# Attention and two MLPs on one core: all gate sums made first, and one TensorE loop written out

### What does this kernel compute?

```python
# attention: q, k, v (4, 8, 576, 64), f (4, 8, 576)
scores = (q @ k^T) / sqrt(64)
cum    = cumsum(log(clip(f, 1e-4, 1)), axis=-1)      # the gate sums, one row per head
scores = where(causal, -1e9, scores + cum[..., :, None] - cum[..., None, :])
attn   = softmax(scores);  x = (attn @ v), heads side by side -> (2304, 512)
# first MLP: 512 -> 2048 -> 512
h = x @ w_in;  x = max(0.01 * h, h) @ w_out
# second MLP: 512 -> 1024 -> 512
h = x @ w_in2;  s = h * softmax(h);  x = layernorm(s) * g_ln @ w_out2
```

### What was edited?

The separate path of the first head's gate row is gone. The gates of all heads are clipped, logged, scaled and summed on 32 partitions at the start. TensorE spreads row 0 of the sums to 128 partitions by two products with a matrix whose first row is one, and ScalarE copies the two halves to `dec[0]`. The first head's split is made in two column parts, and the high part of head 1's q moves from GpSimd to ScalarE. The order of SyncE's loads changes. In the first MLP, TensorE's loop over chunks 1 to 4 is written out; ScalarE's and VectorE's loops stay.

```diff
 @block.sync
-sp.dma_start(first_gate[:], f[0:1, :].to_broadcast([P, S])).then_inc(first_gate_dma, 16)
+sp.dma_start(gate[:], f).then_inc(gate_dma, 16)
 load_qk(0, 0, True)
-sp.dma_start(gate[:], f).then_inc(gate_dma, 16)
 sp.dma_start(ident[:], ident_in).then_inc(const_dma, 16)
 load_qk(0, 1, True)
-for hh in range(2):
-    load_v(0, hh, True)
-load_qk(1, 0, False)
 sp.wait_ge(gate_step, 4)
 sp.dma_start(cum_dram, gate_cum[:]).then_inc(gate_dma, 16)
+load_v(0, 0, True)
 sp.wait_ge(gate_dma, 32)
 load_decay(0, 1, True)
+load_v(0, 1, True)
+load_qk(1, 0, False)

 @block.gpsimd
-    nc.gpsimd.tensor_scalar(q_hl[hh][:, 0:S], ...).then_inc(qk_hi, 1)
+    if not first:
+        nc.gpsimd.tensor_scalar(q_hl[hh][:, 0:S], ...).then_inc(qk_hi, 1)
...
-nc.gpsimd.tensor_scalar(k_hh[0][:], qk_raw[0][:, 1, :], ...).then_inc(first_hi, 1)
+for c0, c1 in FIRST_COLS:                  # ((0, 2 * P), (2 * P, S))
+    nc.gpsimd.tensor_scalar(k_hh[0][:, c0:c1], qk_raw[0][:, 1, c0:c1], ...).then_inc(first_k_hi, 1)

 @block.scalar
-act.wait_ge(first_step, 1)
-nc.scalar.activation(first_gate[:], first_gate[:], ACT.Ln).then_inc(first_step, 1)
+act.wait_ge(gate_step, 1)
+nc.scalar.activation(gate_ln[:], gate[:], ACT.Ln).then_inc(gate_step, 1)
+act.wait_ge(dve_consts, 3)
+nc.scalar.activation(table_load[0:HEADS, :], gate_one[:, 0:1], ACT.Exp)
 act.wait_ge(qk_dma[0], 32)
 act.wait_ge(consts, 2)
-nc.scalar.activation(q_hl[0][:, 0:S], qk_raw[0][:, 0, :], ACT.Copy).then_inc(first_hi, 1)
-act.wait_ge(gate_step, 1)
-nc.scalar.activation(gate_ln[:], gate[:], ACT.Ln).then_inc(gate_step, 1)
-act.wait_ge(dve_consts, 3)
-nc.scalar.activation(table_load[:], gate_one[:, 0:1], ACT.Exp)
+for c0, c1 in FIRST_COLS:
+    nc.scalar.activation(q_hl[0][:, c0:c1], qk_raw[0][:, 0, c0:c1], ACT.Copy).then_inc(first_q_hi, 1)
+for half in range(2):
+    act.wait_ge(first_row, half + 1)
+    nc.scalar.activation(dec[0][:, HALF * half:HALF * half + HALF], bank[:, 6 + half, 0:HALF], ACT.Copy
+                         ).then_inc(first_dec, 1)
+act.wait_ge(qk_dma[1], 32)
+nc.scalar.activation(q_hl[1][:, 0:S], qk_raw[1][:, 0, :], ACT.Copy).then_inc(qk_hi, 1)

 @block.vector
-(first_gate: clip, scale, scan into dec[0])
 dve.wait_ge(gate_dma, 16)
 nc.vector.tensor_scalar(gate[:], gate[:], F_MIN, 1.0, ALU.max, ALU.min).then_inc(gate_step, 1)
+dve.wait_ge(gate_step, 2)
+nc.vector.tensor_scalar(gate_ln[:], gate_ln[:], -(D ** 0.5), None, ALU.mult).then_inc(gate_step, 1)
+dve.wait_ge(gate_step, 3)
+dve.wait_ge(dve_consts, 3)
+nc.vector.tensor_tensor_scan(gate_cum[:], gate_one[:], gate_ln[:], 0.0, ALU.mult, ALU.add).then_inc(gate_step, 1)
 dve.wait_ge(const_dma, 16)
+nc.vector.tensor_copy(pick_first[:], ident[0:HEADS, 0:1].to_broadcast([HEADS, P])).then_inc(pick_done, 1)
 nc.vector.tensor_copy(identb[:], ident[:]).then_inc(dve_consts, 1)
-(k_ll[0] and the low half of q_hl[0], each in one piece)
+(k_ll[0] and the low half of q_hl[0], each in the two parts of FIRST_COLS)
...
-    if k == 0: (scale gate_ln and scan gate_cum, between the blocks 0 and 1 of the first head)

 @block.tensor
+pe.wait_ge(pick_done, 1)
+pe.wait_ge(gate_step, 4)
+for half in range(2):
+    mm(bank[:, 6 + half, 0:HALF], pick_first[:], gate_cum[:, HALF * half:HALF * half + HALF],
+       start=True, stop=True).then_inc(first_row, 1)
 pe.wait_ge(consts, 5)
...
-with pe.Fori(0, (CHUNKS - 2) // 2) as m:
-    chunk(2 * m + 1, 1, False)
-    chunk(2 * m + 2, 0, False)
-chunk(CHUNKS - 1, 1, False)
+for cn in range(1, CHUNKS):
+    chunk(cn, cn % 2, False)
```

More of the change, by code:

```diff
@@ L94, in mlp_attention_kernel @@
         xs_at = [top[0]]
+        xs_start = top[0]
         xh = [None, None]
@@ L121, in mlp_attention_kernel @@
         sc = [place(f"sc{i}", [P, P * (i + 1)], F32, a) for i in range(QB)]
-        pt_at = [a[0]]
+        gate_at = [xs_start]
         pt_late = NF - -(-QB * S // 512)
@@ L136, in mlp_attention_kernel @@
         assert a[0] <= top[0]
[L137 to L141, removed]
+        gate = place("gate", [HEADS, S], F32, gate_at)
+        gate_ln = place("gate_ln", [HEADS, S], F32, gate_at)
+        gate_one = place("gate_one", [HEADS, S], F32, gate_at)
+        gate_cum = place("gate_cum", [HEADS, S], F32, gate_at)
+        pick_first = place("pick_first", [HEADS, P], F32, gate_at)
+        assert gate_at[0] <= xs_end
         w2inh = place("w2inh", [P, KD, FF2], F32R, win_at)
@@ L178, in mlp_attention_kernel @@
         gate_step = sem("gate_step")
-        first_gate_dma = sem("first_gate_dma")
-        first_step = sem("first_step")
+        pick_done = sem("pick_done")
+        first_row = sem("first_row")
+        first_dec = sem("first_dec")
         consts = sem("consts")
@@ L189, in mlp_attention_kernel @@
         qk_hi = sem("qk_hi")
-        first_hi = sem("first_hi")
+        first_q_hi = sem("first_q_hi")
+        first_k_hi = sem("first_k_hi")
         qk_lo = sem("qk_lo")
@@ L279, in mlp_attention_kernel @@
         rinv_rows = bank[:, row_bank:row_bank + 2, :].rearrange("p a b -> p (a b)")[:, row_column:row_column + S]
+        FIRST_COLS = ((0, 2 * P), (2 * P, S))
         def turned_view(k, i):
@@ L326, in load_qk @@
                     if isinstance(g, int) and g == 2:
-                        sp.wait_ge(first_lo, 2)
+                        sp.wait_ge(first_lo, 4)
                     else:
@@ L469, in split_qk @@
                 pool.sem_inc(waited)
-                nc.gpsimd.tensor_scalar(q_hl[hh][:, 0:S], qk_raw[hh][:, 0, :], 1.0, 1.0, ALU.mult, ALU.mult).then_inc(qk_hi, 1)
+                if not first:
+                    nc.gpsimd.tensor_scalar(q_hl[hh][:, 0:S], qk_raw[hh][:, 0, :], 1.0, 1.0, ALU.mult, ALU.mult
+                                            ).then_inc(qk_hi, 1)
                 nc.gpsimd.tensor_scalar(k_hh[hh][:], qk_raw[hh][:, 1, :], 1.0, 1.0, ALU.mult, ALU.mult).then_inc(qk_hi, 1)
@@ L499, in _ @@
             pool.wait_ge(qk_dma[0], 32)
-            nc.gpsimd.tensor_scalar(k_hh[0][:], qk_raw[0][:, 1, :], 1.0, 1.0, ALU.mult, ALU.mult).then_inc(first_hi, 1)
+            for c0, c1 in FIRST_COLS:
+                nc.gpsimd.tensor_scalar(k_hh[0][:, c0:c1], qk_raw[0][:, 1, c0:c1], 1.0, 1.0, ALU.mult, ALU.mult
+                                        ).then_inc(first_k_hi, 1)
             split_qk(0, 1, True)
@@ L549, in _ @@
         def _(act):
-            act.wait_ge(first_step, 1)
-            nc.scalar.activation(first_gate[:], first_gate[:], ACT.Ln).then_inc(first_step, 1)
-            act.wait_ge(qk_dma[0], 32)
-            act.wait_ge(consts, 2)
-            nc.scalar.activation(q_hl[0][:, 0:S], qk_raw[0][:, 0, :], ACT.Copy).then_inc(first_hi, 1)
             act.wait_ge(gate_step, 1)
@@ L558, in _ @@
             act.wait_ge(dve_consts, 3)
-            nc.scalar.activation(table_load[:], gate_one[:, 0:1], ACT.Exp)
+            nc.scalar.activation(table_load[0:HEADS, :], gate_one[:, 0:1], ACT.Exp)
+            act.wait_ge(qk_dma[0], 32)
+            act.wait_ge(consts, 2)
+            for c0, c1 in FIRST_COLS:
[6 more added lines that the diff above has]
+            nc.scalar.activation(q_hl[1][:, 0:S], qk_raw[1][:, 0, :], ACT.Copy).then_inc(qk_hi, 1)
             def exp(hp, k):
@@ L743, in _ @@
                 nc.vector.memset(sums[p][:], SUM_EPS).then_inc(dve_consts, 1)
[L745 to L752, removed]
             dve.wait_ge(gate_dma, 16)
             nc.vector.tensor_scalar(gate[:], gate[:], F_MIN, 1.0, ALU.max, ALU.min).then_inc(gate_step, 1)
+            dve.wait_ge(gate_step, 2)
+            nc.vector.tensor_scalar(gate_ln[:], gate_ln[:], -(D ** 0.5), None, ALU.mult).then_inc(gate_step, 1)
+            dve.wait_ge(gate_step, 3)
+            dve.wait_ge(dve_consts, 3)
+            nc.vector.tensor_tensor_scan(gate_cum[:], gate_one[:], gate_ln[:], 0.0, ALU.mult, ALU.add
+                                         ).then_inc(gate_step, 1)
             dve.wait_ge(const_dma, 16)
+            nc.vector.tensor_copy(pick_first[:], ident[0:HEADS, 0:1].to_broadcast([HEADS, P])).then_inc(pick_done, 1)
             nc.vector.tensor_copy(identb[:], ident[:]).then_inc(dve_consts, 1)
[L758 to L761, removed]
+            for part, (c0, c1) in enumerate(FIRST_COLS):
+                dve.wait_ge(first_k_hi, part + 1)
+                nc.vector.tensor_tensor(k_ll[0][:, c0:c1], qk_raw[0][:, 1, c0:c1], f32(k_hh[0][:, c0:c1]), ALU.subtract
+                                        ).then_inc(first_lo, 1)
+                dve.wait_ge(first_q_hi, part + 1)
+                nc.vector.tensor_tensor(q_hl[0][D:P, c0:c1], qk_raw[0][D:P, 0, c0:c1], f32(q_hl[0][D:P, c0:c1]),
+                                        ALU.subtract).then_inc(first_lo, 1)
             def by_part(t, i):
@@ L776, in decay @@
                 dve.wait_ge(sc_ready, s + 1)
-                if k == 0 and isinstance(hp, int) and hp == 0:
-                    dve.wait_ge(first_step, 4)
+                if k < 3 and isinstance(hp, int) and hp == 0:
```

(5 more changed lines are left out.)

### What does the profiler show before the change?

One profiled execution on the slowest core, in us unless ns is written; L12 is line 12 of the kernel. 1 busy time (PEld: TensorE's weight loads), 2 busy tenths in 40 slices (PEclk: granted clock), 3 DMA queues, 4 the chain that ended last, 5 costly groups with the idle time before them and its releaser, 6 DMA issues.

```text
span 844.6 us, 15353 instructions
## 1 busy us (share of the span) xinstructions
PE 821.7 (97%) x4792; PEld 751.2 (89%) x4792; DVE 541.0 (64%) x1227; ACT 383.0 (45%) x870; POOL 259.3 (31%) x272
## 2 busy tenths in 40 slices
PE   3999999999999999999999999999999999999998
PEld 3788888888889999999989999999999888888886
DVE  5788988888889644333434433434455888888872
ACT  4789999998931111111101111211114665666543
POOL 5678787787665200000000000000263311111100
PEclk9899999999989999999999999999999999999999
DMA  6666665656334310000000000000040233333441
GB/s 146 153 160 151 152 155 150 148 150 166 96 102 141 96 38 1 1 1 1 1 3 2 1 1 1 1 0 2 17 158 26 100 109 143 135 131 127 142 137 50
DMA packets 57501, 69.54 MB, mean 82 GB/s; under 512 B 23472, under 2 KB 40496, under 8 KB 57456
## 3 DMA queue, kind: packets, MB, share of 16 engines
q1 hardware_dynamic: 57456, 68.91, 29.2%
HBM read 55.19 MB, written 13.71 MB: 82 GB/s over the span
## 4 chain that ended last, share of the span: by engine, by line
PE 93%; DVE 2%; issue 2%; ACT 1%; POOL 1%; DMA 0%; ACTq 0%; DVEq 0%
PE bank L1115 23%; PE bank L1131 16%; PE bank L1169 10%; PE bank L1061 8%; PE bank L1135 8%; PE bank L1191 8%; PE bank L1028 6%; PE bank L1015 4%; PE bank L1011 4%; PE bank L1194 4%; PE bank L1039 1%; PE bank L1014 1%; POOL w2outl L534 0%; ACT sc L568 0%; POOL x2l L529 0%
## 5 line engine op out<-in xcount | busy, mean ns | idle before, releaser
L642 ACT ACTIVATE slope_h<-bank 128x384 f32<-128x384 f32 x96 | 47.3, 492 | 329.4 <-PE bank L1115 329.4
L892 DVE TENSOR_TENSOR g<-bank,slope_h 128x384 f32<-128x384 f32 x96 | 53.5, 557 | 205.9 <-ACT slope_h L642 205.8
L1115 PE MATMUL bank<-xl,winh 128*128 128x384 f32 x384 | 128.5, 335 | 1.1 <-issue 1.1
L1115 PE MATMUL bank<-xh,winh 128*128 128x384 f32 x384 | 128.7, 335 | 0.5 <-issue 0.5
L1131 PE MATMUL bank<-gh,wouth 128*128 128x384 f32 x384 | 128.4, 334 | 0.4 <-DVE gh L896 0.4
L1115 PE MATMUL bank<-xh,winl 128*128 128x384 f32 x384 | 128.5, 335 | 0.0
L1131 PE MATMUL bank<-gh,woutl 128*128 128x384 f32 x384 | 128.3, 334 | 0.0
L508 POOL TENSOR_SCALAR w2inh<-win_raw 128x512 fp32r<-128x512 f32 x8 | 5.5, 688 | 323.7 <-PE bank L1115 321.5
L568 ACT ACTIVATE sc<-sc,negmax 128x128 f32<-128x128 f32 (+4 forms) x160 | 96.1, 601 | 16.7 <-DVE negmax L784 15.4
L784 DVE CUSTOM_DVE_ANT_0 sc<-bank,dec 128x128 f32<-128x128 f32 (+4 forms) x160 | 85.8, 537 | 21.2 <-PE bank L1028 11.5
L790 DVE TENSOR_TENSOR ptl<-bank,pth 128x128 fp32r<-128x128 f32 (+4 forms) x160 | 76.7, 479 | 9.4 <-ACT pth L577 8.5
(11 more groups left out here) (108 smaller groups left out, 1759.8 us busy)
## 6 DMA issues: line engine op xcount, KB each, us to landing
qk_raw<-in_qkT SPq DMA_DIRECT2D x64, 288.0 KB, 4.3
dec<-cum_scratch SPq DMA_DIRECT2D x31, 288.0 KB, 3.3
y_scratch<-yq SPq DMA_DIRECT2D x17, 512.0 KB, 2.7
yT<-y_scratch SPq DMA_DIRECT2D x68, 128.0 KB, 2.8
win_raw<-in_w_in SPq DMA_DIRECT2D x24, 256.0 KB, 3.0
wout_raw<-in_w_out SPq DMA_DIRECT2D x18, 256.0 KB, 2.7
out_x<-o_t SPq DMA_DIRECT2D x18, 256.0 KB, 2.9
v_raw<-in_v SPq DMA_DIRECT2D x32, 128.0 KB, 3.1
```

The lines of the kernel that those rows point to most:

```text
L1115: last = mm(o, w[:, n, k, :], x[:, k, :], start=(m == 0), stop=(m == len(passes) - 1))
```

### How fast was the old version?

| | |
|---|---|
| time, median of three (range) | 848.83 us (848.69 to 849.17) |
| the profiled execution's own time | 846.63 us |
| its span | 844.6 us |
| TensorE busy in the span | 821.7 us, 97% |
| VectorE, ScalarE, GpSimd busy | 541.0, 383.0, 259.3 us |
| mean granted TensorE clock | 0.992 of full |
| stretches of the kernel, roughly | attention to 232 us, the two MLPs behind it |

### What happened to the run time?

Change in run time: -1.3%.

The changed kernel took 837.08 us (median of four, 836.58 to 837.94) against 848.76 us before: a ratio of 0.9866, 95% interval 0.9849 to 0.9883, or 11.7 us less. The forecast was 843.2 us.

The account below looks back on a forecast made before the run. TensorE was taken to set the time, so only its standstill could be won: 848.8 us less 4 us at the start and 1.6 us at the first MLP's loop gave about 843.2 us, range 840.3 to 846.3.

Parts of the forecast that it names:

- TensorE's idle time at the start: Attention start: 11.0 us before the first score plus waits of 1.35 and 2.21 us, some 14.6 us, becoming about 10.5.
- the first score: Start of the kernel: with the 288 KB broadcast gone and the first split halved, it could begin near 9 us.
- the two waits for the gates: TensorE's standstills before 15.91 us (1.35 us) and 22.82 us (2.21 us); with the scan made first, both mostly go.
- a wait for GpSimd: Behind the start: GpSimd needs some 6 us for head 1's split, so about 1.5 us of idle time comes back.
- the old 22.8: Start, slower case: GpSimd's splits of heads 1 and 2 hold TensorE back until 22.8 us, as before the change.
- The products that spread the first row: Ahead of the first score in TensorE's program: two products and two copies, together costing 1 to 2 us.
- Idle 14.6 becomes about 10.5: 4 us won: Start of the kernel: TensorE's standing still falls from 14.6 to about 10.5 us, taken as 4 us off the time.
- Its term: First MLP: TensorE waited 1.6 us in two places for issue at the loop's edges; written out, these 1.6 us go.
- Fetching the longer program: First MLP, part of the slower case: fetching the written-out program costs what the loop did.
- the way to a slower kernel that the forecast named: Whole kernel: GpSimd's splits hold TensorE, spreading costs 1 us, program fetch cancels the loop's gain: 849.9 us; slower had chance 0.02.
- the price of spreading the first row: Start, slower case: spreading the first row costs 1 us.

### Why was the prediction right in direction and half the size?

The main cause of the 11.7 us is that the sums of the second head's gates arrive early. That took away TensorE's wait for them and shortened its work at half clock behind the wait. In the changed kernel VectorE starts on that head at 14.8 us instead of 22.0. With the load of these sums alone held back, the changed kernel took 844.6 us instead of 837.1, 7.5 us more; that is the time of the kernel before with only the loop written out (844.4 us), so nothing of the new start's gain was left. The held load made TensorE wait 4.90 us, more than the 2.21 us of the kernel before, so the 7.5 us are rather too much for the sums alone; what the earlier first score and the other parts of the start are worth was not isolated.

The loop is the second part: written out alone it gave 3.8 us by the medians (844.4 against 848.2), and put back into the changed kernel it cost 5.0 us (842.1 against 837.1). The start alone, with the loop kept, gave 6.1 us (842.1 against 848.2). These two gains add up to 9.9 us and not to 11.7.

**The standstill.** The forecast put TensorE's idle time at the start at 14.6 us before and 10.5 us after. This held in the two traces: the first score began at 8.93 us (forecast: near 9), the two waits for the gates fell from 3.56 to 0.24 us, and 1.39 us came back as a wait for GpSimd (forecast: 1.5). Together 10.6 us, so 4.0 us of standstill won. GpSimd held TensorE back until 20.9 us, not until the old 22.8. The products that spread the first row took 2.28 us of TensorE where the forecast had 1 to 2 for products and copies together, but the first score came when it was forecast.

**The step that failed: "Idle 14.6 becomes about 10.5: 4 us won".** The sum counted time in which TensorE stands still, and took its work to cost the same afterwards. It did not. TensorE's granted clock fell to half with the standstill, for 6.8 us in the trace of the kernel before, 3.4 us after the change, and 10.2 us with the sums held and a wait of 4.9 us. The three products of a 384-column score took 0.88 us at half clock and 0.48 at full, start to start (12.39 to 13.27 and 37.09 to 37.57 us in the kernel before), so a microsecond of such work costs 0.45 us more than it would at full clock. For the 4.0 us of standstill, the two traces show 6.2 us up to the first MLP; by that estimate 1.5 of the other 2.2 us are the shorter half-clock stretch. The row that said so was in the forecast's own evidence, the window from 22.8 to 40 us at 0.80 of full clock; it was read for its busy time alone.

That the clock is a cost of its own was shown in the kernel before, with products that nobody reads put into the 2.2 us standstill: TensorE's first product behind the standstill started no earlier (22.98 against 22.82 us), and yet the first MLP began 2.7 us earlier (238.4 against 241.1 us). In the timed runs that kernel took 841.6 us (848.2 before), and one in which 30 idle instructions moved the same loop as far took 844.9 (847.6 before): 3.9 us apart. With the loop written out, the same filling took the time from 844.4 to 841.7 us, which is less sure, as the executions of the first spread over 5.5 us.

How long the clock stays down does not follow from the wait alone. With the start of the changed kernel, a wait of 1.39 us was followed by 3.4 us at half clock in one trace and a wait of 1.26 us by none in another. In two traces with the start of the kernel before, TensorE had not left half rate when the wait of 2.01 or 1.77 us came, and worked on at half rate until about 29 and past 31 us. At the end of the attention, behind waits of 1.1 us, every trace has another stretch at half clock: 6.8 us in most, 3.4 in one and 10.2 in one.

The Trainium skill, "TensorE: Matmul & The Clock Gate", Part 1, says that the throttled state is the default, at 1.2 GHz, and that activity releases it to 2.4. The traces agree: the 384-column product takes 0.67 us early and 0.42 later.

**The loop.** Its term was 1.6 us from one trace, and was too small: 3.8 us by the medians, with an interval of the ratio (0.9928 to 0.997) that allows 2.5 to 6.1. What was wrong was to take the waits for a property of the loop. With the same loop they came to 1.6 us in the kernel before, 2.7 us with the new start ahead of them, and none after 30 idle instructions were put ahead of TensorE's program, which alone brought 844.9 against 847.6 us. So they depend on where the loop lies in the program; written out, no such wait is left.

The Trainium skill, "Runtime: NRT & Kernel Launch", Instruction fetch mechanics, says that a taken branch to code which is no longer held forces a fetch before execution goes on. This fits: the two loops that waited fetched 21 packets of instructions each in the first MLP, the two moved ones that did not wait fetched 12.

**The rivals.** Fetching the longer program cost nothing: no issue wait is left in the first MLP, and its instruction packets went from 21 to 18. GpSimd held TensorE back 1.39 us only. Of the way to a slower kernel that the forecast named, only the price of spreading the first row came, without a later first score. (Its 849.9 us is 0.1 above what its own terms give.)

**What stays open.** The two profiled executions differ by 8.7 us, the medians by 11.7, and the gains of the start and of the loop, each made alone, fall 1.8 us short of the sum. Executions of the kernel before range from 846.3 to 849.2 us. That half-rate work varies between executions was seen: up to the first MLP, three traces with the start of the kernel before took 240.8 to 242.3 us, and two with the start of the changed kernel 233.4 and 234.9. That it makes up these 3 us was not shown, since only one execution of the kernel before was traced.

### What carries over to other kernels?

Read the granted clock beside the busy time in the stretch behind every wait of the engine that sets the time: a wait is paid twice when the clock falls behind it. Taking the wait away can return both; filling it with unused work returns the clock's part and leaves the wait. Price a loop's issue waits as a range, not as one trace has them, for any edit ahead of the loop can move them. When one trace and the median differ, as by 2 us here, forecast from several executions.

### What was not expected of the hardware?

Added work made the kernel faster: 15 products, 2.70 us of TensorE's time in a standstill, gave 841.6 us instead of 848.2 with the loop kept, part of it through the clock and part through the loop's place. The granted clock of the profile does not show the half-rate start: the windows view gives 1.00 from 0 to 22.8 us of the kernel before (third column from the end), while rows there take 0.67 us for a product that takes 0.42 at full rate.

```profile
0.00:22.80 22.80, 8.24 (x32) 6.36 (x33) 12.02 (x29) 8.98 (x21) 12.36 (x20) 1.00 0.72 154
```

The execution at half rate until past 31 us lists a mean clock of 0.996. The durations of one form, early and late, tell what that number leaves out.
